# Values loaded by batch, and blocks of 48 queries and 54 keys, in the attention ahead of a mixture of experts

### What does this kernel compute?

```python
def _attn_ref(q, k, v):                       # (4, 8, 576, 64)
    ...
    q_d = q.reshape(B, H, Sd, factor, D).mean(axis=3)      # k_d, v_d alike; factor 4
    out_d = sm_attn(q_d, k_d, v_d)
    out_up = np.repeat(out_d, factor, axis=2)
    mask = np.abs(pos[:, None] - pos[None, :]) < factor
    scores = scale * np.matmul(q, k.transpose(0, 1, 3, 2))
    scores = np.where(mask, scores, -1000000000.0)
    ...                                       # softmax over the keys
    return out_up + np.matmul(attn, v)

x = attn_out.transpose(0, 2, 1, 3).reshape(2304, 512)
x = _moe_ref(x, expert_emb, tau, w1, w2)      # 8 experts, 512 -> 1024 -> 512
return _moe2_ref(x, w_in, w_out)              # 512 -> 2048 -> 512
```

### What does the change do?

Blocks hold 48 queries and 54 keys: 12 blocks a head (64 rows are computed for each). Two blocks lie beside each other in `pin`, 64 columns apart, and one transpose turns both, so that the second one's keys come to lie from partition 64 on. Values are loaded for a whole batch at a time, in rows of 2 KB (`vwin`) and runs of 8 KB (`vq`), in portions over the steps; `vq` and the second `vwin` lie in space of the second expert's weights. Queries and keys have four buffers in place of three. `add_v` is issued at another place of the step, and the quarters of the first weights at other steps. `mask`, `down` and the copies follow the new sizes (`QM` for 64).

```diff
-QB = 64
+QM = 64
+QB = 48
 HALO = FACTOR - 1
 NKW = QB + 2 * HALO
 NJ = S // QB
-NST = (NJ + 1) // 2
+NST = NJ // 2
 SW = NST * NKW
+NE = NST // 2
+KHI = QM + NKW
...
-        vwin = put("vwin", [NKW, 3, NJ, 2 * D])
-        vq = [put("vq0", [KD, 2, FACTOR, 2 * D])]
+        qb = put("qb", [P, 4, S])
+        kb = put("kb", [P, 4, S])
+        vwin = [put("vwin0", [KHI, NST, DM])]
...
+        vq = at("vq", [KD, 2, FACTOR, DM], F32, LOW + SLOTB)
+        vwin.append(at("vwin1", [KHI, NST, DM], F32, LOW + SLOTB + SLOTB // 2))
...
-        pin = put("pin", [P, 3, 2, SW])
+        pin = put("pin", [P, 3, 2 * NST, QM])
...
-        QUARTER_AT = (4, 7, 10, 13)
+        QUARTER_AT = (4, 5, 8, 9)
+        VPARTS = [[(0, 0, 1), (0, 1, 2)], [(0, 3, 3)], [(1, NST, 3)], [(1, NST + 3, 2), (1, NJ - 1, 1)]]
...
-            def load_v(g):
-                b, p = divmod(g, NP_)
-                cols = slice(p * 2 * D, (p + 1) * 2 * D)
-                for j in (0, NJ - 1):
-                    sp.dma_start(vwin[:, g % 3, j, :], vtok[b, WIN[j]:WIN[j] + NKW, cols])\
-                        .then_inc(s_vw[g % 3], 16)
-                mid = vtok[b, WIN[1]:WIN[1] + NKW, cols]
-                mid = bass.AP(tensor=mid.tensor, offset=mid.offset, ap=[[DM, NKW], [QB * DM, NJ - 2], [1, 2 * D]])
-                sp.dma_start(vwin[:, g % 3, 1:NJ - 1, :], mid).then_inc(s_vw[g % 3], 16)
-
-            def load_vq(g):
-                b, p = divmod(g, NP_)
-                for c in range(2):
-                    rows = vtok[b, c * KD * FACTOR:(c + 1) * KD * FACTOR, p * 2 * D:(p + 1) * 2 * D]
-                    sp.dma_start(vq[g % 2][:, c, :, :], rows.rearrange("(p r) n -> p r n", r=FACTOR))\
-                        .then_inc(s_vq[g % 2], 16)
+                    sp.dma_start(kb[:, g % 4, :], kT[b, p]).then_inc(s_qk[g % 4], 16)
+
+            def load_v(b, part):
+                for a, j, n in VPARTS[part]:
+                    src = vtok[b, WIN[j]:WIN[j] + NKW, :]
+                    src = bass.AP(tensor=src.tensor, offset=src.offset, ap=[[DM, NKW], [QB * DM, n], [1, DM]])
+                    sp.dma_start(vwin[b % 2][a * QM:a * QM + NKW, j % NST:j % NST + n, :], src).then_inc(s_vw[b % 2], 16)
+
+            def load_vq(b, c):
+                rows = vtok[b, c * KD * FACTOR:(c + 1) * KD * FACTOR, :]
+                sp.dma_start(vq[:, c, :, :], rows.rearrange("(p r) n -> p r n", r=FACTOR)).then_inc(s_vq[c], 16)
...
-            load_vq(0)
-            load_v(0)
+            load_vq(0, 0)
+            load_vq(0, 1)
+            load_qk(3)
+            for part in range(NP_):
+                load_v(0, part)
             for s in range(NPAIR):
                 sp.wait_ge(s_score, 2 * (s + 1))
                 if s == 0:
                     sp.wait_ge(s_down0, 1)
-                if s + 3 < NPAIR:
-                    load_qk(s + 3)
-                if s == 0:
-                    load_vq(1)
-                if s < 2:
-                    load_v(s + 1)
-                if 2 <= s:
-                    sp.wait_ge(s_vp, s - 1)
-                    load_vq(s)
-                if s >= 4:
-                    sp.wait_ge(s_o6, s - 3)
-                    load_v(s - 1)
+                if s + 4 < NPAIR:
+                    load_qk(s + 4)
                 if s in QUARTER_AT:
                     load_quarter(*divmod(QUARTER_AT.index(s), 4))
+                if s >= NP_ - 1 and s - (NP_ - 1) < NP_ * (B - 1):
+                    b, part = divmod(s - (NP_ - 1), NP_)
+                    if b >= 1 and part == 0:
+                        sp.wait_ge(s_o6, NP_ * b)
+                    load_v(b + 1, part)
+                if s % NP_ >= NP_ - 2 and s // NP_ + 1 < B:
+                    sp.wait_ge(s_vp, s + 1)
+                    load_vq(s // NP_ + 1, s % NP_ - (NP_ - 2))
+            sp.wait_ge(s_vp, NPAIR)
             load_quarter(1, 0)
-            sp.wait_ge(s_o6, NPAIR - 3)
-            load_v(NPAIR - 1)
             load_quarter(1, 1)
...
-            def pool_v(g):
-
-                gp.wait_ge(s_vq[g % 2], 32 * (g // 2 + 1))
-                if g >= 2:
-                    gp.wait_ge(s_dv, g - 1)
-                v4 = vq[g % 2]
-                gp.tensor_tensor(vpool[:, g % 2, 0], v4[:, 0, 0:2, :], v4[:, 0, 2:4, :], ALU.add)
-                gp.tensor_tensor(vpool[:, g % 2, 1], v4[:, 1, 0:2, :], v4[:, 1, 2:4, :], ALU.add).then_inc(s_vp, 1)
+            def pool_v(n):
+
+                b, half, c = n // NP_, n // 2 % 2, n % 2
+                gp.wait_ge(s_vq[c], 16 * (b + 1))
+                if n >= 2:
+                    gp.wait_ge(s_dv, n - 1)
+                v4 = vq[:, c, :, half * 4 * D:(half + 1) * 4 * D]
+                gp.tensor_tensor(vpool[:, n % 2], v4[:, 0:2, :], v4[:, 2:4, :], ALU.add).then_inc(s_vp, 1)
...
-                if s >= 8 and 0 <= s - 1 < NPAIR:
-                    pool_v(s - 1)
...
-                if 0 <= s - 1 and s < 8:
-                    pool_v(s - 1)
+                    pool_v(0)
+                    pool_v(1)
+                if 2 <= s < NPAIR:
+                    pool_v(s)
...
-                    st, r = divmod(j, 2)
-                    if j == NJ - 1:
-                        r = 1 - i
+                    a, idx = divmod(j, NST)
+                    st, r = idx // 2 * 2 + a, idx % 2
                     h = slice(i * D, (i + 1) * D)
-                    return pe.matmul(banks[r * QB:(r + 1) * QB, score_bank(g) + i, st * NKW:(st + 1) * NKW], q[h, j * QB:(j + 1) * QB],
-                                     k[h, WIN[j]:WIN[j] + NKW], start=False, stop=stop)
+                    return pe.matmul(banks[r * QM:(r + 1) * QM, score_bank(g) + i, st * NKW:(st + 1) * NKW],
+                                     q[h, QS[j]:QS[j] + QM], k[h, WIN[j]:WIN[j] + NKW], start=False, stop=stop)
 
                 def down(i, c):
                     h = slice(i * D, (i + 1) * D)
...
-                    for st in range(NST - 1):
-                        m = pe.transpose(banks[0:NKW, 3 + i, st * P:(st + 1) * P],
-                                         pin[:, g % 3, i, st * NKW:(st + 1) * NKW], ident[:])
+                    for e in range(NE):
+                        two = pin[:, g % 3, i * NST + 2 * e:i * NST + 2 * e + 2].rearrange("p s n -> p (s n)")
+                        m = pe.transpose(banks[0:KHI, 3 + i, e * P:(e + 1) * P], two[:, 0:KHI], ident[:])
...
-                pe.wait_ge(s_dv, g + 1)
-                pe.wait_ge(s_vw[g % 3], 48 * (g // 3 + 1))
+                b, p = divmod(g, NP_)
+                pe.wait_ge(s_dv, 2 * (g // 2) + 2)
+                pe.wait_ge(s_vw[b % 2], 16 * sum(map(len, VPARTS)) * (b // 2 + 1))
                 if g:
                     pe.wait_ge(s_xa, g)
                 for kc in range(2):
                     for i in range(2):
                         h = slice(i * D, (i + 1) * D)
-                        pe.matmul(OA[h, OD_AT:OD_AT + SD], vd[0:KD, g % 3, kc, h], pdT[:, g % 2, kc, i, :],
+                        pe.matmul(OA[h, OD_AT:OD_AT + SD], vd[0:KD, g // 2 % 2, kc, g % 2 * 2 * D + i * D:g % 2 * 2 * D + (i + 1) * D], pdT[:, g % 2, kc, i, :],
                                   start=(kc == 0), stop=(kc == 1))
-                for j in range(NJ):
-                    for i in range(2):
-                        h = slice(i * D, (i + 1) * D)
-                        dst = OA[h, j * QB:(j + 1) * QB] if j < NST else OB_[h, (j - NST) * QB:(j - NST + 1) * QB]
-                        m = pe.matmul(dst, vwin[:, g % 3, j, h], pT[:, g % 2, i, j * QB:(j + 1) * QB],
-                                      start=True, stop=True)
-                    if j == NST - 1:
-                        m.then_inc(s_o5, 1)
+                for e in range(NE):
+                    for r in range(2):
+                        for a, bank in ((0, OA), (1, OB_)):
+                            idx = 2 * e + r
+                            j = a * NST + idx
+                            keys, at = slice(a * QM, a * QM + NKW), e * P + r * QM + j * QB - QS[j]
+                            for i in range(2):
+                                h = slice(i * D, (i + 1) * D)
+                                m = pe.matmul(bank[h, idx * QB:(idx + 1) * QB],
+                                              vwin[b % 2][keys, idx, p * 2 * D + i * D:p * 2 * D + (i + 1) * D],
+                                              pT[keys, g % 2, i, at:at + QB], start=True, stop=True)
                 m.then_inc(s_o6, 1)
...
-                act.wait_ge(s_o5, g + 1)
+                act.wait_ge(s_o6, g + 1)
...
-            def add_v(g):
-
-                dve.wait_ge(s_vp, g + 1)
-                if g >= 3:
-                    dve.wait_ge(s_o6, g - 2)
-                dve.tensor_tensor(vd[:, g % 3], vpool[:, g % 2, :, 0], vpool[:, g % 2, :, 1], ALU.add)\
+            def add_v(n):
+
+                m, c = n // 2, n % 2
+                dve.wait_ge(s_vp, n + 1)
+                if m >= 2 and c == 0:
```

(134 more changed lines are left out.)

34 lines of the change are left out of this document (12 added, 22 removed).

### Where does the old version spend its time?

One profiled execution on the slowest core, in us unless ns is written; L12 is line 12 of the kernel. 1 busy time (PEld: TensorE's weight loads), 2 busy tenths in 40 slices (PEclk: granted clock), 3 DMA queues, 4 the chain that ended last, 5 costly groups with the idle time before them and its releaser, 6 DMA issues.

```text
span 862.4 us, 16121 instructions
## 1 busy us (share of the span) xinstructions
PE 842.5 (98%) x5813; PEld 722.7 (84%) x5816; DVE 548.3 (64%) x800; ACT 508.0 (59%) x911; POOL 201.0 (23%) x279
## 2 busy tenths in 40 slices
PE   6998999999999999999999999999999999999998
PEld 3787778788888888888888999998999999999997
DVE  6778777999999999999986563233243233234222
ACT  4788787889888988898895542223223223223222
POOL 7677765741001032420001002002002001001000
PEclk9999999999999999999999999999999999999999
DMA  9599887367487376521103102202201200300001
GB/s 226 172 219 216 232 242 258 137 213 289 169 312 266 113 261 197 168 81 39 38 25 72 14 2 76 35 1 73 37 0 56 49 5 36 64 9 15 23 1 37
DMA packets 78148, 96.62 MB, mean 112 GB/s; under 512 B 37896, under 2 KB 57208, under 8 KB 73984
## 3 DMA queue, kind: packets, MB, share of 16 engines
q1 hardware_dynamic: 68032, 47.89, 21.9%
q0 software_dynamic: 9872, 47.53, 15.7%
q10 hardware_dynamic: 176, 0.31, 0.1%
HBM read 72.97 MB, written 18.81 MB: 106 GB/s over the span
## 4 chain that ended last, share of the span: by engine, by line
PE 84%; POOL 7%; issue 3%; SPq 2%; DVE 2%; DMA 2%; ACT 1%; POOLq 0%; DVEq 0%; ACTq 0%
PE banks L1099 77%; PE banks L1161 2%; POOL pin L612 2%; PE banks L1106 1%; DMA vwin<-in_vtok 1%; PE banks L1081 1%; POOL vpool L620 1%; POOL vpool L621 1%; POOL pool_a L600 1%; SPq L446 1%; POOL pool_a L603 1%; DVE elo L1857 1%; SPq L456 1%; POOL qd L601 1%; DMA kb<-in_kT 0%
## 5 line engine op out<-in xcount | busy, mean ns | idle before, releaser
L1857 DVE TENSOR_TENSOR elo<-wslot,ehi 128x1024 fp32r<-128x1024 f32 x196 | 237.5, 1227 | 18.7 <-ACT ehi L1410 12.0
L1410 ACT ACTIVATE ehi<-wslot 128x1024 fp32r (+1 forms) x196 | 205.9, 1059 | 18.6 <-PE banks L1099 17.7
L1958 DVE SCALAR_TENSOR_TENSOR fg<-fraw 128x384 f32<-128x384 f32 x96 | 53.6, 558 | 212.1 <-ACT fraw L1534 211.6
L1534 ACT ACTIVATE fraw<-banks 128x384 f32<-128x384 f32 x96 | 47.2, 492 | 227.5 <-PE banks L1099 227.5
L1099 PE MATMUL banks<-zhi,winhi 128*128 (+1 forms) x384 | 129.6, 338 | 0.2 <-DVE winlo L1875 0.2
L1099 PE MATMUL banks<-zhi,winlo 128*128 (+1 forms) x384 | 129.5, 337 | 0.0
L1099 PE MATMUL banks<-zlo,winhi 128*128 (+1 forms) x384 | 129.0, 336 | 0.0
L1099 PE MATMUL banks<-wouthi,flo 128*128 128x512 f32 x288 | 114.0, 396 | 0.0
L1099 PE MATMUL banks<-woutlo,fhi 128*128 128x512 f32 x288 | 113.7, 395 | 0.0
L1099 PE MATMUL banks<-wouthi,fhi 128*128 128x512 f32 x288 | 112.1, 389 | 0.5 <-issue 0.3
L833 POOL DMA_INDIRECT out_x<-o_sb,row_tok x15 | 14.7, 978 | 311.6 <-ACT o_sb L1525 308.6
(11 more groups left out here) (239 smaller groups left out, 1444.3 us busy)
## 6 DMA issues: line engine op xcount, KB each, us to landing
wslot<-in_w POOLq DMA_DIRECT2D x24, 1024.0 KB, 7.1
wslot<-in_w SPq DMA_DIRECT2D x8, 1024.0 KB, 6.1
xr<-xs SPq DMA_DIRECT2D x25, 272.0 KB, 3.3
ys<-y_sb SPq DMA_DIRECT2D x25, 256.0 KB, 2.6
qb<-in_qT SPq DMA_DIRECT2D x16, 288.0 KB, 5.1
vq<-in_vtok SPq DMA_DIRECT2D x32, 144.0 KB
kb<-in_kT SPq DMA_DIRECT2D x15, 288.0 KB, 8.3
vwin<-in_vtok SPq DMA_DIRECT2D x16, 245.0 KB
```

What stands on the lines that cost most here:

```text
L1410: act.activation(ehi[:, ring_at(k), :], wslot[:, chunk_cols(offs[dt], matrix, half, c)], ACT.Copy).then_inc(s_ehi, 1)
L1534: act.activation(fraw[:, f % 2, :], banks[:, f % 2, 0:TB], ACT.Copy).then_inc(s_fhev, 1)
L1857: dve.tensor_tensor(elo[:, ring_at(k), :], wslot[:, chunk_cols(offs[dt], matrix, half, c)], ehi[:, ring_at(k), :].bitcast(F32), ALU.subtra ...
L1958: dve.scalar_tensor_tensor(out=fg[:, f % 2, :], in0=fraw[:, f % 2, :], scalar=0.01, in1=fraw[:, f % 2, :], op0=ALU.mult, op1=ALU.max).then ...
```

### How long did it take before?

| | |
|---|---|
| time, median of 3 runs | 857.71 us (856.85 to 858.33) |
| profiled execution | 864.15 us, its span 862.4 us |
| TensorE busy over the span | 842.5 us (98%) |
| VectorE, ScalarE, GpSimd busy | 548.3, 508.0, 201.0 us |
| DMA | 78148 packets, 96.62 MB, 37896 packets under 512 B |
| by SyncE's queue, 0 to 140 us | 25993 packets, 26.70 MB |

### What was predicted before the run?

The prediction took a loop between GpSimd and VectorE, 7.20 us a pair, to bound the attention. Opening it to 6.5 us over 14 periods gave 857.7 - 10 = 847.7 us, transfer terms offsetting; forecast 848 us, range 842 to 855.

### What happened to the run time?

The edit cost 1.7% of the run time.

The changed kernel takes 873.76 us (median of 4, 872.14 to 874.91) against 858.02 us for the kernel before: a ratio of 1.0173 (95% interval 1.0134 to 1.0212), 15.7 us slower. The profiled execution took 873.43 us with a span of 871.7 us. The profiled execution of the kernel before was one of its longer ones (864.15 us, mean granted clock 0.995, where its usual runs take 857 us at 0.999 to 1.000), so the two traces lie only 9.3 us apart.

The account below looks back on a forecast made before the run.

Parts of the forecast that it names:

- Opening the loop of GpSimd and VectorE: In the attention, moving `add_v` behind the sums and `add_down` cuts the period from 7.2 to 6.5 us, gaining 10 us.
- the next bound: In the attention once the loop opens: TensorE at 6.2 to 6.4 us a step, VectorE and ScalarE at about 6.
- over 14 periods: 14 x (7.2 - 6.5): In the attention, the shorter period of all engines holds for 14 periods and saves 10 us.
- The transfers: Loads in the attention: longer runs give back 1 to 2 us; a shorter stage and fuller start take 1 to 2.
- longer rows: Value loads in runs of 2 and 8 KB instead of 512 bytes lower the DMA share, giving back 1 to 2 us.
- a shorter stage and a fuller start: Same bytes in a shorter attention, and a whole batch of values loaded at the start, take 1 to 2 us back.
- The other side: Whole-batch values ahead of each batch's first output bind on transfers: about 3 us lost at four batches, 860 us; slower 0.08.
- The blocks: TensorE in the attention: four fewer transposes a pair, 48 instead of 36 output records, its step 6.2 to 6.4 us.

### Why was the prediction wrong?

The prediction was 848 us, faster; measured was 873.8 us against 858.0 us.

**The main cause.** The values' transfers, in the form that the change gives them, stop TensorE, and its clock falls to half behind the stops. Without the windows of the three later batches the kernel took 861.3 us (ratio 1.0030 where the full change has 1.0173): about 12 of the 15.7 us. With all the bytes, but windows loaded pair by pair and all values in rows of 512 bytes, it took 861.5 us (1.0038). Either alone gave less: 868.3 us with the windows pair by pair, 872.2 us with only the rows cut. Two kinds of stop were seen. The first output of a batch waits until the whole batch has landed (4.31 us at 61 us in the changed kernel; 13.37 us with the rows cut, where the last portion was also issued late, since SyncE had four times as many transfers to issue). The kernel before, which loads pair by pair, waited 0.8 us in all for its windows. And TensorE runs out of instructions: it stopped for 2.39 us up to 44.26 us inside its score products, waiting for nothing else.
```profile
q1 hardware_dynamic: 139, 0.50, 89.5%
q8 instruction: 1, 0.02, 3.9%
```

In the traces of all the kernels run, between 15 and 130 us, there are 25 stops of over 1 us in which TensorE waited for nothing else, and each ended 1.0 to 1.7 us after a 16 KB packet of this queue had landed. The packet here took 1.25 us, and those of the kernel before took 0.95 to 1.45 us, so what is late is its start. That the packets carry TensorE's instructions, and that the values' transfers hold them back, is argued: no trace shows what is in a packet or when it was asked for. The Trainium skill, "Runtime: NRT & Kernel Launch", section "Instruction fetch mechanics", says that instructions are refilled in blocks of 16 KiB, 256 instructions, over the sequencer's own DMA queue, at a cost "mostly hidden"; the block size agrees with these packets, the hiding does not hold here. Mending one kind of stop alone moved the time to the other: with the windows issued sooner, and the first weights at their old steps, the waits for values fell from 4.3 to 1.0 us, those for instructions rose from 3.8 to 10.4 us, and the time stayed at 871.2 us. How the 12 us divide between the two kinds is not shown.

**Opening the loop of GpSimd and VectorE: right for the first steps, not for the later ones.** The prediction took `add_v` ahead of the row sums as the link that set 7.2 us a pair, and foresaw 6.5 us for 14 periods, 10 us in all. The link was there: with `add_v` moved alone, in the kernel before, two periods between 40 and 54 us fell to 6.7 us with TensorE's work as it was. With the value rows cut to 512 bytes the four periods before the long wait were 5.7 to 6.2 us, better than foreseen. But in the later steps the next bound was wrong. The prediction put VectorE at about 6 us a step. In some steps from 79 us on VectorE also works on the routing to the experts (`cand`, `run`, `pos`, `away`: 1.7 us), and `add_v` takes it 1.04 instead of 0.42 us. In two such steps it is busy for 6.94 of 7.18 us and 6.96 of 7.20 us, without a wait, at full clock. Two periods of the changed kernel (us, then busy us of TensorE, its weight loads, VectorE, ScalarE and GpSimd, clock, DMA share, GB/s):

```profile
78.85:86.03 7.18, 6.69 (x200) 5.50 (x192) 6.94 (x16) 6.16 (x21) 4.87 (x6) 1.00 0.90 268
107.37:114.57 7.20, 6.39 (x154) 5.10 (x158) 6.96 (x16) 5.73 (x18) 5.88 (x8) 1.00 0.69 216
```

GpSimd, which scatters rows of tokens in the second of them and not in the first, still waits for VectorE's row sums ahead of `normalise`:

```profile
105.63 1.01 POOL L635 DMA_INDIRECT xs<-x_sb,pidx  x1
107.37 1.27 POOL L609 TENSOR_TENSOR pin<-pin,rs 128x648 f32<-128x648 f32 x1 [0.73 <-DVE rs L1644]
...
112.87 1.01 POOL L635 DMA_INDIRECT xs<-x_sb,pidx  x1 [0.16 <-issue]
114.57 1.26 POOL L609 TENSOR_TENSOR pin<-pin,rs 128x648 f32<-128x648 f32 x1 [0.68 <-DVE rs L1644]
```

The period behind the first of them (86.03 to 93.77 us) is 7.7 us and ends with a scatter on GpSimd, which `normalise` follows at once. So the step that failed is "over 14 periods: 14 x (7.2 - 6.5)": a period read at 37 to 51 us was carried over steps that hold other work, with VectorE at 6 where it came to 6.9 us. Without the later windows the mean of the 14 periods was 6.84 us, in the kernel with values pair by pair and in short rows 6.72 us, before 7.07 us and not 7.2: at most 14 x (7.07 - 6.72) = 4.9 us. And `add_v` moved alone, in the kernel before, made it slower: 863.5 us against 857.9 (ratio 1.0049, interval 1.0011 to 1.0086).

**The transfers: failed by its size.** The prediction set longer rows (1 to 2 us given back) against a shorter stage and a fuller start (1 to 2 us taken): nothing in sum. The share did fall, from 0.86 to 0.69 over the first 140 us, but not by the longer rows: with every value row cut back to 512 bytes, and all else as changed, it was 0.68. And it was the wrong number to look at. The prediction also read 9.50 us of the chain as a wait for `vwin`; they are the time of a transfer, and TensorE itself waited 0.8 us in all for its windows in that trace. So loading by batch, put at nothing in sum, cost some 12 us. What counts is when the last byte of a batch lands, and when TensorE's instructions come. The start alone was not it: with 1.3 MB of windows and the fourth pair taken out of it the second `normalise` came 2.1 us earlier and the time stayed at 873.4 us. Nor was the bunching of the first weights (871.6 us with them at their old steps).

**The clock: missed.** No term of the sum allowed that a stop of 2 to 4 us costs more than itself. In the changed kernel's trace 12 us of full-speed time were not granted (mean clock 0.986), in that of the kernel before 4 us (0.995), and in its usual executions under 1 us.

**The other side.** The prediction named the way, "the values of a whole batch, wanted ahead of each first output of a batch", at 860 us with a chance of 0.08. It took 3 us for each of four batches; in the changed kernel's trace the second batch's wait alone, 4.31 us, with TensorE at a mean clock of 0.53 in the 7 us behind it, made a gap of 14.9 us between two `normalise`. It had no term for late instructions.

**The blocks: right.** TensorE's 48 output records took 0.92 us instead of 1.22 for 36. Its step was put at 6.2 to 6.4 us; with the value rows cut, two periods in which it was busy throughout took 6.17 and 6.11 us.

**Left open.** Some 3 us of the loss remain when the values are loaded pair by pair in short rows. One candidate is `add_v`, which takes 1.04 us in place of 0.42 where it runs beside `normalise`; in the steps that VectorE fills (6.95 of 7.19 us in that kernel too, 63.20 to 70.39 us) this adds to the period. No run put it back in the changed kernel. Cutting a transfer into rows of 512 bytes also made four transfers of it, and no run tells the two apart. Another part that was not tried is the number of rows of a window: 54 instead of 70 (see the last section).

### What carries over to other kernels?

A transfer that is wanted as a whole has to be measured by the landing of its last byte against its first use, not by the share of busy DMA engines: in the changed kernel TensorE waited for its windows while that share fell to 0.07. Loading by batch made one use wait for the windows of four pairs, whose last part was issued one step ahead. A period read from the chain of waits holds only for the steps with the same work in them, and an opened loop is worth no more than the next engine leaves. And where TensorE is the bound, each stop of 2 us or more is to be priced with the slow clock behind it.

### What did the runs show of the hardware?

- **TensorE's instructions can be late.** Between 15 and 130 us such waits came to 10.4 us in the kernel with the windows issued sooner and to 1.7 us in the kernel before; all 25 stops of over 1 us ended 1.0 to 1.7 us behind the landing of a 16 KB packet of the instruction queue.
- **A VectorE addition of two SBUF operands takes 1.04 us instead of 0.42 beside a GpSimd `normalise`.** In the changed kernel:

```profile
107.37 1.27 POOL L609 TENSOR_TENSOR pin<-pin,rs 128x648 f32<-128x648 f32 x1 [0.73 <-DVE rs L1644]
107.87 1.05 DVE L1624 TENSOR_TENSOR vd<-vpool 72x256 f32<-72x256 f32 x1
```

  It ends 0.28 us behind `normalise`, as one that waited for it would. The Trainium skill, "SBUF — State Buffer", section "Who interferes with whom", says that a VectorE instruction with two SBUF inputs contends with a GpSimd instruction that reads SBUF; the trace agrees. Beside four GpSimd instructions in a row it took 3.56 us, in the kernel before with `add_v` moved alone.
- **Transfers of 54 rows seem to use 9 of the 16 DMA engines.** TensorE waits for the second batch's windows from 61.6 to 65.9 us. The busy share of the DMA engines, 58 to 66 us, in slices of 0.2 us, in tenths:

```profile
DMA  7666495656565556565665544220000900319959
```

  From 59 to 62.6 us the share stays mostly at 0.5 to 0.6, about 9/16 = 0.56. Counting the packets in flight gives a median of 9 at 60 to 63 us, and 12 at 64 to 66 us, where the 8 KB runs of `vq` (72 rows) are under way; the kernel before, with windows of 70 rows, had medians of 15 and 16 at 90 to 95 and 95 to 100 us. The Trainium skill, "DMA: Bandwidth & Descriptors", section "Why a DMA increments its semaphore by 16 and not by 1", says that a transfer is spread over the largest number up to 16 that divides its outer dimension; the counts for 54 and 72 rows agree, and with 70 rows other transfers were in flight too. That this lengthens the waits is argued: every run with the new blocks kept the 54 rows.
- **The end of a batch can hang on one DMA engine.** Behind 63.45 us the rest of the windows came as packets of 2 KB one behind the other, one every 0.08 us, until the last had landed at 64.93 us. In the first part of this, before the runs of `vq` start, the other engines stand idle (63.5 to 64.2 us; packets, MB, share):

```profile
q1 hardware_dynamic: 9, 0.02, 6.8%
```

  Why one engine was behind the others no run shows.
